# Turning before scoring in the last slot of every second pair of heads

### What is the reference?

```python
scores = scale * q @ k.T                       # per batch and head, 576 x 576
thresh = max(scores, axis=-1) - tau
scores = where(scores >= thresh, scores, -1e9)
attn   = exp(scores - max(scores)); attn /= sum(attn) + 1e-9
x      = attn @ v                              # heads joined: 2304 x 512
h      = x @ moe_w_in                          # 512 -> 2048
g      = where(h >= 1, h, where(h <= -1, 0, (h + 1)**2 / 4))
x2     = g @ moe_w_out                         # 2048 -> 512
h2     = x2 @ moe2_w_in                        # 512 -> 1024
s      = h2 * softmax(h2)
out    = layernorm(s) * g_ln @ moe2_w_out
```

### What does the change do?

In slot 17 of a body alone (`m % BODY == BODY - 1`), TensorE turns tile 13 first and then scores tile 17; before, it was the other way round. In the same slot ScalarE copies tile 13's turned blocks out ahead of the exponential of tile 16; before, it was the exponential first. The slot comes eight times, once for each two pairs. VectorE's and GpSimd's order stays, and so does all that is computed.

```diff
@@ ScalarE, slot(d, m)
                 else:
                     copy_unit()
                     copy_sums()
+                    if m % BODY == BODY - 1:
+                        if tile_lives(d, m - TURN_LAG):
+                            copy_a(d, m - TURN_LAG)
                     if tile_lives(d, m - 1):
                         exponential(d, m - 1)
-                if tile_lives(d, m - TURN_LAG):
+                if m % BODY != BODY - 1 and tile_lives(d, m - TURN_LAG):
                     copy_a(d, m - TURN_LAG)
                 store_sums()
@@ TensorE, slot(d, m)
-                if m % 2 == 0:
+                if m % BODY == BODY - 1:
+                    turn_tile()
+                    score_tile()
+                elif m % 2 == 0:
                     weigh_blocks()
                     turn_tile()
                     score_tile()
```

### Where does the old version spend its time?

How to read it: one execution, slowest core, us unless ns; L and a number is a source line. 1 busy time by engine, 2 the same in 40 slices (tenths; PEclk the granted TensorE clock), 3 DMA queues, 4 the chain that set the end, 5 groups by cost and what they waited for, 6 DMA issues and landing times.

```text
span 952.0 us, 19986 instructions
## 1 busy us (share of the span) xinstructions
PE 928.8 (98%) x6400; PEld 827.6 (87%) x6400; DVE 501.0 (53%) x1178; ACT 430.6 (45%) x826; POOL 495.3 (52%) x777
## 2 busy tenths in 40 slices
PE   5999999999999999999999999999999999999998
PEld 4777777777777799999999999999999888888886
DVE  5888888888888455323232323232344544444443
ACT  4777777777777544323232323232324422222221
POOL 6888788888885487333333242333473333333330
PEclk9999999999999999999999999999999999999999
DMA  5435544444333100000000001020033111111101
GB/s 136 127 99 145 135 108 119 133 129 126 97 110 106 45 2 26 26 25 25 27 25 26 25 3 46 0 70 2 11 102 111 59 45 45 44 44 44 44 23 34
DMA packets 62646, 60.67 MB, mean 64 GB/s; under 512 B 13328, under 2 KB 54288, under 8 KB 62608
## 3 DMA queue, kind: packets, MB, share of 16 engines
q1 hardware_dynamic: 51152, 46.02, 17.4%
q10 hardware_dynamic: 11456, 14.16, 4.4%
HBM read 36.18 MB, written 14.16 MB: 53 GB/s over the span
## 4 chain that ended last, share of the span: by engine, by line
PE 94%; ACT 2%; DVE 1%; issue 1%; POOL 0%; DMA 0%; ACTq 0%; SPq 0%; POOLq 0%; DVEq 0%
PE rows_ps L1177 21%; PE rows_ps L1233 10%; PE bank_d L1112 9%; PE rows_ps L1129 9%; PE turn_a L1092 7%; PE turn_a L1197 5%; PE turn_b L1197 5%; PE bank_d L1197 5%; PE bank_c L1197 5%; PE bank_d L1255 5%; PE bank_c L1255 5%; PE bank_c L1080 2%; PE turn_b L1097 2%; PE turn_a L1243 1%; PE turn_b L1243 1%
## 5 line engine op out<-in xcount | busy, mean ns | idle before, releaser
L430 POOL TENSOR_TENSOR act_l<-gate,act_h 128x288 fp32r<-128x288 f32 x128 | 103.2, 806 | 224.0 <-ACT act_h L955 224.0
L735 DVE TENSOR_TENSOR gate<-rows_ps,half_relu 128x288 f32<-128x288 f32 x128 | 58.6, 458 | 264.4 <-ACT half_relu L951 264.4
L1177 PE MATMUL rows_ps<-x_h,wi_h 128*128 128x288 f32 x512 | 151.7, 296 | 0.0
L1177 PE MATMUL rows_ps<-x_h,wi_l 128*128 128x288 f32 x512 | 151.2, 295 | 0.0
L1177 PE MATMUL rows_ps<-x_l,wi_h 128*128 128x288 f32 x512 | 150.6, 294 | 0.0
L955 ACT ACTIVATE act_h<-gate 128x288 fp32r<-128x288 f32 x128 | 57.0, 445 | 153.9 <-PE bank_d L1197 89.9
L675 DVE SCALAR_TENSOR_TENSOR probs<-rows_ps,thresh,probs 128x576 f32<-128x576 f32 x144 | 117.4, 815 | 16.9 <-ACT probs L864 16.6
L864 ACT ACTIVATE probs<-rows_ps,row_max 128x576 f32<-128x576 f32 x144 | 106.8, 742 | 34.5 <-DVE row_max L669 33.7
L669 DVE TENSOR_REDUCE row_max<-rows_ps 128x1 f32<-128x576 f32 x144 | 107.9, 752 | 24.7 <-PE rows_ps L1129 21.3
L1129 PE MATMUL rows_ps<-k_t,q_t 128*128 128x288 f32 x640 | 115.7, 316 | 3.8 <-DVE q_t L657 2.3
L951 ACT ACTIVATE half_relu<-rows_ps,halves 128x288 f32<-128x288 f32 x128 | 63.9, 499 | 119.2 <-PE rows_ps L1177 118.9
(11 more groups left out here) (138 smaller groups left out, 2076.1 us busy)
## 6 DMA issues: line engine op xcount, KB each, us to landing
q_t<-q_t SPq DMA_DIRECT2D x30, 320.0 KB, 4.4
stage<-in_moe_w_in SPq DMA_DIRECT2D x24, 256.0 KB, 3.0
x_raw<-x_scratch SPq DMA_DIRECT2D x8, 576.0 KB, 3.9
x_scratch<-x_sb ACTq DMA_DIRECT2D x8, 576.0 KB, 3.1
q_raw<-in_q SPq DMA_DIRECT2D x16, 256.0 KB, 2.6
k_raw<-in_k SPq DMA_DIRECT2D x16, 256.0 KB, 2.6
v_raw<-in_v SPq DMA_DIRECT2D x16, 256.0 KB, 2.7
wo_raw<-in_moe_w_out SPq DMA_DIRECT2D x8, 512.0 KB, 3.8
```

The lines of the kernel that those rows point to most:

```text
L430: pool.tensor_tensor(dst, src, rounded.bitcast(F32), ALU.subtract).then_inc(done, 1)
L1177: ins = pe.matmul(rows_ps[:, 0, m % 2, 0:CH], w[:, t, P * f:P * f + P], x[:, e, t, :], start=(i == 0), stop=(i == len(jobs) - 1))
```

### How fast was the old version?

| what | value |
|---|---|
| time, median of 3 runs | 953.46 us (952.5 to 954.01) |
| time of the profiled execution | 953.85 us |
| its span | 952.0 us |
| TensorE matmuls, busy | 928.8 us (98%) |
| share of TensorE in the chain that ended last | 94% |
| VectorE, ScalarE, GpSimd busy | 501.0, 430.6, 495.3 us |
| score matmul (L1129), 640 of them, mean | 316 ns |
| row maximum (L669), 144, mean | 752 ns |
| mask (L675), 144, mean | 815 ns |
| exponential (L864), 144, mean | 742 ns |
| copy of the four turned blocks (L838), 144, mean | 598 ns |
| granted clock of TensorE, mean | 0.999 |

### Did it help?

Change in run time: +0.37%.

The change makes the kernel slower: 956.38 us (median; 955.98 to 958.57) against 953.5 us measured beside it, a ratio of 1.0037 with a 95% interval of 1.0027 to 1.0046, so some 3.5 us (2.6 to 4.4); the two medians differ by 2.9 us. The profiled execution of after took 958.57 us, span 956.8 us.

The account below looks back on a forecast made before the run. The prediction took TensorE to bound the attention, with a delayed chain through VectorE's mask costing 0.57 us per slot: 7.5 x 0.57 = 4.3 us more, so 957.8 us, 955.2 to 959.6 us in 8 of 10 cases.

Parts of the forecast that it names:

- The wait at which the change aims: Slot 18's turn of tile 14 idles 0.67 us for ScalarE's copy of tile 13; it should shrink or go.
- A second chain: Score 17, maximum, fifth block's copy, mask of tile 16, score 18: 3.09 us whatever TensorE does between.
- ScalarE's swap: Slot 17: copy and exponential, 0.60 and 0.74 us, are done before the mask could start, so order doesn't matter.
- The opposite case: Mask has hidden slack, score 18 follows the turn; eight 0.67 us waits go, 948.1 us; faster by over 0.2%: 0.07.
- A turn ahead of the scores: In slot 17 it takes 0.57 us, so score 17 through score 18 all come some 0.57 us later.
- the sum: Eight slots give 8 x 0.57 = 4.6 us, or 7.5 x 0.57 = 4.3 us if the last loses nothing.
- TensorE has no other wait that would take up the delay: No other large TensorE wait absorbs the delay, so each slot's 0.57 us counts in full.
- The eighth slot: The last slot, with no score 18 behind it, may lose nothing; hence 7.5 x 0.57 instead of 8 x 0.57 us.

### Why was the prediction right?

The change made the kernel 2.9 us slower by the medians (953.5 to 956.38 us, ratio 1.0037, interval 1.0027 to 1.0046). The main cause: TensorE's score of tile 18 must wait for VectorE's mask of tile 16, VectorE comes to that mask only behind the maximum of tile 17, and the change puts a turn of 0.54 us ahead of tile 17's scores. From score 17 to score 18 the chain took 3.09 us before and 3.08 us after, so score 18 comes as much later as score 17 does. With the chain shortened by VectorE's copying tile 13's fifth block early, the kernel took 955.37 us; with the maximum in that chain cut to half its columns as well, 953.48 us, a ratio of 1.0002 to before, though TensorE's turn still stood ahead.

- The wait at which the change aims would go, and more idle time come elsewhere: right. TensorE's 0.67 us wait for ScalarE's copy of tile 13 in each such slot is gone from the loop (7.0 us of such waits in all before, 1.5 after). Waits of 0.38 us for VectorE's block copy and 0.40 us for the mask took its place, 0.78 us together in each such slot of the loop.
- A second chain ends at almost the same moment and has no slack: right. With ScalarE's swap alone, which made tile 16's exponential and mask late and left TensorE as it was, score 18 came 0.84 us later and the kernel took 959.07 us. The opposite case, that the mask has slack and the time falls to 948.1 us, is out with that.
- A turn ahead of the scores delays them by 0.57 us: 0.54 measured.
- ScalarE's swap (the copy ahead of the exponential) doesn't matter beside TensorE's new order: right. With TensorE's new order alone the kernel took 956.5 us. Under TensorE's old order the same swap costs 5.7 us.
- What was too large is the sum, 4.3 us (957.8). The step that failed is that TensorE has no other wait that would take up the delay, so that 0.57 us stay in each slot. Score 19, which needs the mask of tile 17, had one, of 0.11 us: before, the exponential of tile 17 stood in ScalarE's queue behind the copy of tile 13, the mask of tile 17 stood idle 0.19 us for it, and score 19 followed the turned unit by 0.47 us; after, by 0.36. Since TensorE turns tile 13 earlier, that copy is out of the way. The rows list no wait at score 19, so this link is worked out from the distances; with the fifth block copied early, where that mask again stood idle 0.15 us, score 19 again came late, 0.43 us behind the unit. It is TensorE's order that gives this back, as score 19 follows score 18 by 0.99 us with TensorE's part alone too. So 0.54 - 0.11 = 0.43 us stay per body, and seven bodies give 3.0 us.
- The eighth slot, in the tail behind the loop, was taken for half a term (some 0.3 us): from score 16 to the weighing behind slot 19 it took 5.78 us before and 5.90 after, 0.1 us. 3.0 + 0.1 = 3.1 us, beside 2.9 us measured.

### What carries over to other kernels?

A gap's releaser is only the wait that ended last. Before filling the gap, look for a second chain through the same stretch, measured from its first link to its last, and ask whether the change starts that chain later. The Trainium skill, in "Perfetto Trace Analysis", section "Optimization Strategy", advises to find what blocks the gaps of the engine to be optimised and to make that dependency start sooner or complete faster. The trace here agrees on the blocker (0.67 us behind ScalarE's copy), and the measured 956.38 us shows that removing it isn't enough where another dependency ends with it and starts later by the change. In this kernel, where a score buffer is shared two tiles apart, issuing the scores early (953.5 us) feeds the slow chain of maximum, mask and release, and the turn is a better filler behind the scores than ahead of them (956.38 us). Other fillers were not tried.

### What did the runs show of the hardware that was not expected?

In the profiled execution of after TensorE's clock fell to its lower level in the tail of the attention. Stretches of that trace: length, then busy time and instructions of PE, PEld, DVE, ACT and POOL, granted clock, DMA share, GB/s.

```profile
319.00:321.00 2.00, 1.47 (x9) 0.81 (x7) 1.48 (x3) 1.33 (x4) 1.13 (x3) 1.00 0.81 292
321.00:323.00 2.00, 1.31 (x9) 0.98 (x11) 1.68 (x8) 1.13 (x3) 0.84 (x2) 0.92 0.00 0
323.00:325.00 2.00, 2.00 (x9) 1.06 (x8) 0.00 (x0) 0.01 (x1) 1.09 (x2) 0.50 0.03 8
325.00:327.00 2.00, 2.00 (x14) 2.00 (x13) 0.00 (x0) 0.00 (x0) 0.00 (x0) 0.73 0.00 0
```

The granted clock of 0.50 is the 1.2 GHz level. In the 4 us up to 323 TensorE had been busy for 2.78. Eight weighing matmuls at the fall took 1.74 us from start to the next start (1.01 in the trace of before) and the next twelve of the first layer 2.54 us (1.69), 1.6 us in all; with the 3.1 us of the slots this accounts for 4.7 of the 4.8 us by which the profiled span is longer than that of before. The same stretch of the kernel before was busy for 2.54 of 4 us and kept 1.00, and so did the tails in the profiles of all four experiments. What let the clock fall in this one execution stays open; no run tried it.
